# Second-layer down products of the first token half of a two-layer MoE kernel: seven block products for eight, transposed, with the probabilities in their operand

**Profile.** One profiled execution on the slowest core, in us unless ns is written; L12 is line 12 of the kernel. 1 busy time (PEld: TensorE's weight loads), 2 busy tenths in 40 slices (PEclk: granted clock), 3 DMA queues, 4 the chain that ended last, 5 costly groups with the idle time before them and its releaser, 6 DMA issues.

```text
span 831.9 us, 13015 instructions
## 1 busy us (share of the span) xinstructions
PE 822.5 (99%) x4786; PEld 761.6 (92%) x4786; DVE 545.4 (66%) x866; ACT 258.0 (31%) x499; POOL 462.2 (56%) x498
## 2 busy tenths in 40 slices
PE   8999999999999999999999999999999999999998
PEld 8889999999999999899999999999998998998997
DVE  4799878888888959855545545545545545545545
ACT  3586643333333334322222222222222222222221
POOL 3899996959596758834724524524524425425100
PEclk9999999999999999999999999999999999999999
DMA  9802000101010010101110110110110110110003
GB/s 349 321 36 76 26 26 26 52 26 52 26 30 28 21 51 26 51 2 51 51 50 1 51 51 1 51 52 1 52 52 0 51 51 1 52 51 1 25 14 140
DMA packets 12877, 43.17 MB, mean 52 GB/s; under 512 B 1424, under 2 KB 1808, under 8 KB 12816
## 3 DMA queue, kind: packets, MB, share of 16 engines
q1 hardware_dynamic: 12528, 41.69, 14.0%
q10 hardware_dynamic: 288, 0.65, 0.2%
HBM read 39.19 MB, written 3.15 MB: 51 GB/s over the span
## 4 chain that ended last, share of the span: by engine, by line
PE 87%; DVE 7%; issue 2%; DMA 2%; ACT 1%; SPq 1%; DVEq 0%
PE bank L623 29%; PE bank L622 29%; PE bank L621 29%; DMA ring<-qkv 2%; DVE x_all L1092 1%; DVE x_lo L294 1%; DVE x_sum L290 1%; DVE probs L1072 1%; PE bank L550 0%; DVE x_all L1221 0%; DVE wd_raw L1176 0%; DVE h_lo L1170 0%; DVE h_raw L1164 0%; DVE x_all L1063 0%; DVE bank L1085 0%
## 5 line engine op out<-in xcount | busy, mean ns | idle before, releaser
L621 PE MATMUL bank<-x_hi,w_hi 128*128 128x384 f32 x784 | 263.7, 336 | 0.7 <-DVE x_lo L294 0.4
L623 PE MATMUL bank<-x_lo,w_hi 128*128 128x384 f32 x784 | 262.9, 335 | 0.0
L622 PE MATMUL bank<-x_hi,w_lo 128*128 128x384 f32 x784 | 262.7, 335 | 0.0
L1246 DVE SCALAR_TENSOR_TENSOR out_acc<-bank,p_norm,out_acc 128x512 f32<-128x512 f32 (+1 forms) x181 | 135.1, 747 | 127.4 <-PE bank L623 127.1
L621 PEld LDWEIGHTS bank<-x_hi,w_hi 128*128 128x128 f32 x784 | 147.2, 188 | 7.8 <-issue 2.6
L422 POOL TENSOR_TENSOR w_lo<-w_raw,w_hi 128x256 fp32r<-128x256 f32 x196 | 152.3, 812 | 3.0 <-ACT w_hi L766 0.8
L622 PEld LDWEIGHTS bank<-x_hi,w_lo 128*128 128x128 f32 x784 | 147.2, 188 | 5.5
L623 PE MATMUL bank<-wd_lo,h_hi 128*128 128x512 f32 (+1 forms) x386 | 152.0, 394 | 0.0
L622 PE MATMUL bank<-wd_hi,h_lo 128*128 128x512 f32 (+1 forms) x386 | 151.6, 393 | 0.0
L621 PE MATMUL bank<-wd_hi,h_hi 128*128 128x512 f32 (+1 forms) x386 | 149.8, 388 | 0.8 <-DVE out_acc L1242 0.6
L623 PEld LDWEIGHTS bank<-x_lo,w_hi 128*128 128x128 f32 x784 | 147.1, 188 | 0.0
(11 more groups left out here) (86 smaller groups left out, 990.4 us busy)
## 6 DMA issues: line engine op xcount, KB each, us to landing
w_raw<-wu SPq DMA_DIRECT2D x28, 512.0 KB, 4.3
ring<-qkv SPq DMA_DIRECT2D x23, 512.0 KB, 9.0
wd_raw<-wd SPq DMA_DIRECT2D x22, 512.0 KB, 3.5
out<-out_acc SPq DMA_DIRECT2D x11, 256.0 KB, 2.0
ring<-qkv ACTq DMA_DIRECT2D x1, 512.0 KB, 7.5
y_first<-t_y_decay SPq DMA_DIRECT2D x1, 256.0 KB, 8.3
out<-out_acc SPq DMA_DIRECT2D x2, 128.0 KB, 1.8
small_sb<-small ACTq DMA_DIRECT2D x1, 126.0 KB, 5.4
```

The source lines that it names most:

```text
L621: pe.matmul(dst, s_hi, m_hi, start=first, stop=False, skip_group_check=True)
L622: pe.matmul(dst, s_lo, m_hi, start=False, stop=False, skip_group_check=True)
L623: return pe.matmul(dst, s_hi, m_lo, start=False, stop=last, skip_group_check=True)
L1246: nc.vector.scalar_tensor_tensor(out=to, in0=new, scalar=p, in1=to, op0=ALU.mult, op1=ALU.add).then_inc(posted, 1)
```

**Starting point.**

| what | value |
|---|---|
| time, median of 3 runs | 833.75 us (833.43 to 833.76) |
| span of the profiled execution | 831.9 us |
| PE busy | 822.5 us (99%), 4786 matmuls |
| DVE busy | 545.4 us (66%), 866 instructions |
| POOL busy | 462.2 us (56%), 498 instructions |
| ACT busy | 258.0 us (31%), 499 instructions |
| granted TensorE clock | full in all 40 slices |

**Computes.**

```python
def _moe2_ref(x, domain_probs, w1, w2) -> np.ndarray:   # x 1536 x 512, w1 4 x 512 x 1024, w2 4 x 1024 x 512
    N, D = x.shape
    E = w1.shape[0]
    p = domain_probs / (domain_probs.sum(-1, keepdims=True) + 1e-09)
    out = np.zeros((N, D), dtype=np.float32)
    for e in range(E):
        h = np.maximum(x @ w1[e], 0.0)
        out += p[:, e:e + 1] * (h @ w2[e])
    return out.astype(np.float32)
```

**Change tried.** Units of the first half (`heavy`: 15 of its 16) make their down product transposed, in seven block products of two matmul triples each (`part2`, 14 parts of three 384-column matmuls), which are added to `x_all[0]`. For that the probabilities are multiplied in with the ReLU (`hidden4`, from rows that a DMA broadcasts to all partitions), four block sums are formed (`hidden_sum4`), the seven operands are split in two (`hidden_hi4`, `hidden_lo4`), and GpSimd forms and splits eight blocks of each down weight. The first unit (`light`) is transposed, but in eight products. The second half keeps its tiles. A heavy unit now issues 9 and a plain one 11 of the 20 pieces of a pair. The first half is stored transposed and turned on the host.

```diff
-NEXT0, NEXT1 = (0, 0, 0, 1, 2, 0, 2), (0, 3, 0, 0, 0, 0, 0)
-TILES, TILES_NEXT = (0, 1, 0, 1, 2, 0, 2), (0, 0, 0, 2, 2, 0, 2)
+NEXT = (0, 0, 0, 2, 2, 2, 2)
+CHANGE = ((0, 0, 0, 2, 2, 2, 2), (0, 0, 0, 2, 2, 2, 2), (2, 2, 2, 2, 1, 1, 2), (0, 0, 1, 1, 1, 1, 1))
+PLAIN, HEAVY = (1, 2, 2, 2, 2, 2, 0), (2, 2, 0, 1, 2, 0, 2)
...
+def heavy(q):
+    return UNITS2[q - Q1][1] == 0 and q != Q1
...
+def down_tiles(q):
+    return T1N if q == Q1 else PARTS if heavy(q) else T2N
...
+            def load_p(e):
+                for a in range(2):
+                    if e == 0:
+                        sp.wait_ge(p_stored, 16)
+                        sp.wait_ge(hid_ready, 2 * (Q1 - 1 + a))
+                    else:
+                        sp.wait_ge(hid2_ready, 4 * NE * e)
+                    rows = p_rows[e, SPB * a:SPB * a + SPB, :].rearrange("n t -> (n t)")
+                    sp.dma_start(p_row[a][:, :], rows.unsqueeze(0).to_broadcast([P, TB])).then_inc(p_in[a], 16)
...
+                hi, raw = (wd_hi[d % 2], wd_raw[d % 2][:, 0:NP, :]) if d < DP else (wd4_hi[d % 2], wd4_raw[d % 2][:, :, :])
+                nc.gpsimd.tensor_scalar(hi[:, :, :], raw, 1.0, 1.0, ALU.mult, ALU.mult).then_inc(wd_hi_ready, 1)
...
+            def wd_lo4(d, ws):
+                i, b = d % 2, WS2[ws]
+                nc.gpsimd.tensor_tensor(wd4_lo[i][:, b, :], wd4_raw[i][:, b, :], wd4_hi[i][:, b, :].bitcast(F32),
+                                        ALU.subtract).then_inc(wd_ready, 1)
...
+            def part2(q, i, n):
+                f, s = UNITS2[q - Q1][0], i % 2
+                d = D1 + f
+                _, xs, ws, first, _ = DOWNS[i // 2]
+                pe.wait_ge(wd_ready, wd_count(d, i // 2))
+                pe.wait_ge(hid_split[GROUP_OF[xs]], part_round(f) + 1)
+                pe.wait_ge(posted, n - 1)
+                c = slice(P * s, P * s + P)
+                mm = three(bank[6 + s][:, 0:TB], wd4_hi[d % 2][:, WS2[ws], c], wd4_lo[d % 2][:, WS2[ws], c],
+                           h4_hi[:, HS[xs], :], h4_lo[:, HS[xs], :], first, True)
+                mm.then_inc(down_done, 1)
...
+            def light(q, i, n):
+                d, a = LIGHT[i]
+                pe.wait_ge(wd_ready, wd_count(D1))
+                pe.wait_ge(h_ready, h_count(q) + (3 if a else 4))
+                pe.wait_ge(posted, n - 1)
+                c = slice(P * (d % 2), P * (d % 2) + P)
+                for v in range(2):
+                    block = 4 + 2 * v + d // 2
+                    mm = three(bank[6 + n % 2][:, 0:TB], wd4_hi[D1 % 2][:, block, c], wd4_lo[D1 % 2][:, block, c],
+                               h2_hi[:, v, a, :], h2_lo[v][a][:, :], v == 0, v == 1)
+                mm.then_inc(down_done, 1)
+            def down2(n):
+                q, i = JOBS2[n - DOWN1]
+                if q == Q1:
+                    light(q, i, n)
+                elif heavy(q):
+                    part2(q, i, n)
+                else:
+                    tile2(q, i, n)
...
+            n = DOWN1
+            unit(Q1 + 1, n=n, tiles=CHANGE[0])
+            for i in range(1, len(CHANGE)):
+                n += sum(CHANGE[i - 1])
+                unit(Q1 + 1 + i, 3 if i == 1 else None, n=n, tiles=CHANGE[i])
+            n += sum(CHANGE[-1])
+            for q in range(Q1 + 1 + len(CHANGE), NQ):
+                tiles = HEAVY if heavy(q) else PLAIN
+                unit(q, n=n, tiles=tiles)
+                n += sum(tiles)
...
+            def hidden_hi4(f, g):
+                if g in (0, 2):
+                    act.wait_ge(hid2_ready, 4 * f + (1, None, 4)[g])
+                else:
+                    act.wait_ge(hid_sums, 4 * part_round(f) + g + 1)
+                nc.scalar.activation(h4_hi[:, GROUPS[g], :], h4_raw[:, GROUPS[g], :], ACT.Copy).then_inc(hid_hi_ready[g], 1)
...
+            def unit_heavy(q):
+                f = UNITS2[q - Q1][0]
+                if q > Q1 + 4:
+                    copy_up(q, "M1", m1)
+                copy_up(q, "M6", u2)
+                hidden_hi4(f, 0)
+                copy_up(q, "M7", u3)
+                hidden_hi4(f, 2)
+                hidden_hi4(f, 1)
...
+            def hidden4(q, name):
+                f, s = UNITS2[q - Q1][0], q % 2
+                a = int(name[1]) - 1
+                if f % NE == 0:
+                    dve.wait_ge(p_in[a], 16 * (f // NE + 1))
+                if name == "A11":
+                    dve.wait_ge(c11_ready, q + 1)
+                elif name == "A22":
+                    dve.wait_ge(c22_ready, q + 1)
+                elif name == "A21":
+                    dve.wait_ge(up_done, up_count(q, "M4"))
+                else:
+                    dve.wait_ge(c12_ready, q + 1)
+                src = {"A11": bank[3 * s + 2][:, 0:TB], "A22": c22[:, 0, :], "A21": bank[3 * s][:, 0:TB],
+                       "A12": bank[3 * s + 1][:, 0:TB]}[name]
+                to = src if q == Q1 or name == "A21" else h4_raw[:, HS[name], :]
+                nc.vector.scalar_tensor_tensor(out=to, in0=src, scalar=0.0, in1=p_row[a][:, :], op0=ALU.max,
+                                               op1=ALU.mult).then_inc(hid2_ready, 1)
+            def hidden_sum4(q, to):
+                f = UNITS2[q - Q1][0]
+                a11, a12, a22, s2, s3 = (h4_raw[:, HS[n], :] for n in ("A11", "A12", "A22", "S2", "S3"))
+                a21 = bank[3 * (q % 2)][:, 0:TB]
+                x, y, op, blocks, sums = {"S3": (a11, a21, ALU.subtract, 3, 0), "S2": (a22, s3, ALU.subtract, 2, 1),
+                                          "S1": (a21, a22, ALU.add, 3, 0), "S4": (a12, s2, ALU.subtract, 4, 2)}[to]
+                dve.wait_ge(hid2_ready, 4 * f + blocks)
+                if sums:
+                    dve.wait_ge(hid_sums, 4 * part_round(f) + sums)
+                nc.vector.tensor_tensor(h4_raw[:, HS[to], :], x, y, op).then_inc(hid_sums, 1)
+            def hidden_lo4(f, g):
+                dve.wait_ge(hid_hi_ready[g], part_round(f) + 1)
+                dve.wait_ge(hid_sums, 4 * part_round(f) + (1, 4, 4, 4)[g])
+                nc.vector.tensor_tensor(h4_lo[:, GROUPS[g], :], h4_raw[:, GROUPS[g], :],
+                                        h4_hi[:, GROUPS[g], :].bitcast(F32), ALU.subtract).then_inc(hid_split[g], 1)
+            def post_part(q, i, n):
+                s = i % 2
+                _, _, _, _, (half, a) = DOWNS[i // 2]
+                dve.wait_ge(down_done, n + 1)
+                to = x_all[0][:, 2 * half + s, a, :]
+                dve.wait_ge(posted, n if n == DOWN1 + 8 else n - 1)
+                nc.vector.tensor_tensor(to, bank[6 + s][:, 0:TB], to, ALU.add).then_inc(posted, 1)
...
+            def unit_plain(q, n):
+                f = UNITS2[q - Q1][0]
+                hidden_lo4(f, 1)
+                post2(n)
+                hidden_lo4(f, 2)
+                post2(n + 1, 2)
+                hidden_lo4(f, 3)
+                post2(n + 3, 2)
                 c11(q)
-                post2(q - 1, 1)
+                post2(n + 5, 2)
                 lo11(q)
                 c22_sum(q)
-                post2(q - 1, 2)
+                post2(n + 7, 2)
                 lo22(q)
-                post2(q - 1, 3)
+                post2(n + 9, 2)
                 lo21(q)
                 c12(q)
-                lo12(q)
-                post2(q - 1, 4)
-                post2(q - 1, 5)
+            def unit_heavy(q, n):
+                f = UNITS2[q - Q1][0]
+                lo12(q - 1)
+                post2(n, 4)
+                c11(q)
+                hidden4(q, "A11")
+                post2(n + 4)
+                c22_sum(q)
+                hidden4(q, "A22")
+                post2(n + 5, 2)
+                hidden4(q, "A21")
+                hidden_sum4(q, "S3")
+                c12(q)
+                hidden4(q, "A12")
+                hidden_lo4(f, 0)
+                post2(n + 7)
+                hidden_sum4(q, "S2")
+                hidden_sum4(q, "S1")
+                hidden_sum4(q, "S4")
+                post2(n + 8)
...
-def unpack(got):
+def unpack(out_t, out):
+    first = out_t.transpose(2, 3, 1, 0).reshape(SPJ, CH, DM)
+    got = np.concatenate([first, out])
```

More of the change, by code:

```diff
@@ L249, in build @@
         hid_ready = sem("hid_ready")
+        hid2_ready = sem("hid2_ready")
+        p_stored = sem("p_stored")
+        p_in = [sem(f"p_in{a}") for a in range(2)]
         hid_sums = sem("hid_sums")
@@ L353, in _ @@
                 load_wd(D1 + f)
[L354 to L363, removed]
+                if f % NE == 0:
+                    load_p(f // NE)
+            for parts, half, a in ((8, 0, 1), (10, 0, 0), (12, 1, 1), (14, 1, 0)):
+                sp.wait_ge(posted, down_first(NQ - 2) + parts)
+                c = slice(2 * half, 2 * half + 2)
+                sp.dma_start(out_t[:, c, a, :], x_all[0][:, c, a, :]).then_inc(stored, 16)
+            for i in range(T2N):
+                t = TILES2[i]
+                halves = 2 if i == T2N - 1 else 1
+                for half in range(halves):
```

(87 more changed lines are left out.)

346 lines of the change are left out of this document (220 added, 126 removed).

**Outcome.** Faster: a run takes 1.5% less time than it did.

The changed kernel takes 820.9 us (median of 4 runs, 820.88 to 821.69), the kernel before 833.7 us beside it; the ratio is 0.9852, with a 95% interval of 0.9839 to 0.9865. That is 12.8 us less. 826.5 us was forecast.

The account below looks back on a forecast made before the run. TensorE was taken to bound the second layer: 14.1 us saved over fifteen heavy units would give 819.6 us without new waits, and some 7 us of stalls come back, so 826.5 us, range 819.5 to 836.

Parts of the forecast that it names:

- TensorE's saving: Second layer: 42 narrow matmuls replace 42 narrow and 36 wide less the rest kept, 0.94 us less per heavy unit, 14.1 us.
- VectorE's load: Pair of second-layer units: 8.4 us plain plus about 19.5 heavy, 27.9 us against TensorE's 30.0, 93%.
- The stall of 0.2 to 1.4 us in each pair: TensorE waits for VectorE's work, bunched from a heavy unit's last product into the next unit, in 14 pairs; likeliest about 0.5.
- That about 7 us come back: Stalls of TensorE over 14 pairs, likeliest about 0.5 us each, return some 7 us of the 14.1 us saved.
- That GpSimd's load, the probability rows and ScalarE hide: GpSimd at about 75%, the broadcasts of the probabilities and ScalarE's copies should add no time.
- The other side: VectorE's order makes TensorE wait 1.4 us in every pair, 20 us in all: 839 us; slower by over 0.2% had 0.25.

**Why the prediction was right, and where its terms were off.**

The kernel became faster because TensorE has less to do and is never kept waiting in the steady pairs. Each of 15 heavy units replaces 36 matmuls of 512 columns by 42 of 384. A pair of units fell from 31.28 to 30.23 us, 1.05 us, which is 15.8 us for 15 units; 3.0 us of it were lost in the transition and at the end, and 12.8 us remained (833.7 to 820.9 us). With six matmuls put back into each heavy unit, which makes its matmuls as long as those of the plain tiles, the kernel took 836.5 us, 3.1 above the kernel before on that chip: the gain is these matmuls, and neither the transposed form nor the smaller posts brought any of it.

- **TensorE's saving** was put at 0.94 us a heavy unit, 14.1 us in all. It is 1.05 us and 15.8 us. The mechanism was right. The term was read from counts of matmuls in a stretch of 50 us, which include matmuls cut at its edges. From the repeats of one instruction, 84 narrow and 72 wide matmuls take 31.28 us and 126 and 36 take 30.23, so they cost 0.174 and 0.232 us.
- **VectorE's load** was put at 27.9 us a pair and is busy for 24.2. This was the step that failed, and it failed in two ways. First, the lengths of the low parts (1.26 us) and the sums (0.77) had been taken from the first layer, where GpSimd is busy 80% of the time. In the steady second-layer pairs they are 0.95 and 0.55 us, because GpSimd stands idle for 9 us, waiting for weights, just when VectorE makes them; by its durations the pair is 26.1 us. With nine more GpSimd operations in that pause they took 1.20 and 0.88 us, TensorE waited, pairs of 30.2 us took 31.0 to 32.4, and the kernel took 836.0 us, although VectorE and TensorE had nothing more to do. (That is the median of ten runs from 829.3 to 837.6.) So the longer operations alone bring the stall back.
- Second, **durations were added up and then set against busy time**. 27.9 us of 30.0, 93%, was compared with a first layer that ran without stalls at 87% busy. But the operations of that first-layer stretch add up to some 47 us of 50 by their durations, 94%: by one measure there was no difference to worry about. The remaining 1.9 us between 26.1 and 24.2 is this overlap of neighbours. In the same way a post was held to take 0.55 us against parts that come every 0.52; the record of one is 0.55 us long, but two in a row take 1.01 to 1.08 together, so they follow each other at 0.46 to 0.53 and all but keep up.
- **The stall of 0.2 to 1.4 us in each pair**, likeliest 0.5, did not occur. That VectorE's work is bunched at the end of the heavy unit and the start of the plain one was right: 3.5 us more of VectorE work there made 861 us, and the same work among VectorE's idle moments in the heavy unit 822.4 us. But with the real lengths the stretch has 0.4 to 1.1 us to spare. 1.1 us more cost a steady pair at most 0.2.
- **That about 7 us come back** (the sum of the stalls, taken off the saving) was too much by 4, and the 3.0 that did come back come from a place that the sum did not have. In the transition from the first layer GpSimd has hardly a pause (29.3 us busy of the 30 from 400 us), VectorE's low parts take 1.20 us and its sums 0.87, and three waits of TensorE cost 2.0 us. With GpSimd held back there and in every later round until VectorE was done, the lengths fell to 0.95 and 0.55 and the kernel took 820.3 us against 822.0 on the same chip. The other loss, some 1 us at the end, is parts in a row that wait for each other's banks; this is read from the trace, and the one order tried in its place was no better. Both sizes were off to the same side, the saving 1.7 us too small and the stalls 4.0 us too large, which makes the 5.6 us between 826.5 and 820.9; no term of the sum stood for the places where 3.0 us were lost.
- **That GpSimd's load, the probability rows and ScalarE hide** held in the steady pairs, where no wait of TensorE is listed; in the transition GpSimd's did not. Without the probabilities of the first half (their product and loads left out) the kernel took 821.7 us, beside 820.9 and 822.0 with them, and its pairs 30.23 us.
- **The other side**, 839 us by a wait of 1.4 us in every pair, did not come, but it was near: with GpSimd's pause filled each pair lost 0.7 to 2.1 us and the kernel took 836.0.

**What to carry to other kernels.**

Price a TensorE saving by the distance between repeats, and then ask in which stretch the engine that feeds it is bunched: its load over the whole pair said little here (27 us of 30 took 822 us in one order and 861 in another). A VectorE operation with two sources in SBUF has no length of its own: look up what GpSimd does at that moment, and if it can be shifted, make it wait; that took no work away and gave 1.7 us. And don't set a sum of durations against a busy share: here one was 26.1 us of a pair and the other 24.2.

**What was not expected of the hardware.**

- Three VectorE subtractions of 128 columns took 0.93 us with GpSimd idle and 3.61 us beside its weight operations; with one source in PSUM each took 0.289 us wherever it stood.
- Once TensorE had waited 3.3 us, ten of the next twelve matmuls ran at 0.32 us for 0.17 (granted clock 0.54 and 0.61 in those two stretches of 2 us), 1.5 us more on top of the wait. Twelve small VectorE operations a pair, 3.5 us of work with GpSimd idle, made a pair 7.4 us longer.
- For such waits the trace named GpSimd's `wd_lo` as what ended them in nine cases (29.7 us). In the one followed here, at 452.75 us, the weights of that part had been ready since 420.0 us, and those under way were for the next round; a post of VectorE that the part needs had just ended.
